# Exponentials of an attention score tile issued one PSUM bank at a time

### What does this kernel compute?

```python
q_bits = (np.einsum('bhsd,dk->bhsk', q, proj) > 0)
k_bits = (np.einsum('bhsd,dk->bhsk', k, proj) > 0)
mask = q_bucket[:, :, :, None] == k_bucket[:, :, None, :]
scores = scale * np.matmul(q, k.transpose(0, 1, 3, 2))
scores = np.where(mask, scores, -1000000000.0)
scores = scores - np.max(scores, axis=-1, keepdims=True)
attn = np.exp(scores)
attn = attn / (np.sum(attn, axis=-1, keepdims=True) + 1e-09)
return np.matmul(attn, v)
# then: soft mixture of experts, then
h = x @ w_in
g = h * (1.0 / (1.0 + np.exp(-1.702 * h)))
return g @ w_out
```

### What does the change do?

The exponential becomes two activations of 384 columns, one a bank, each with its own semaphore and its own row sum. The next scores of that bank pair go bank by bank, and each bank waits for its own half. The transposes still start after both halves. The two row sums are added when the denominator is formed.

```diff
-        row_sum = sb("row_sum", [P, 2, TILES])
+        row_sum = sb("row_sum", [P, 2, 2, TILES])
...
-            def scores(m, r, p):
+            def scores(m, r, p, before=None):
                 rows = slice(p * P, (p + 1) * P)
-                for a, b, used in ((stack_a1, stack_b1, P), (stack_a2, stack_b2, D + QUAD)):
-                    for c in range(2):
-                        cols = slice(c * HC, (c + 1) * HC)
+                for c in range(2):
+                    cols = slice(c * HC, (c + 1) * HC)
+                    if before is not None:
+                        pe.wait_ge((probs_left, probs_ready)[c], before + 1)
+                    for a, b, used in ((stack_a1, stack_b1, P), (stack_a2, stack_b2, D + QUAD)):
                         last = nc.tensor.matmul(s_ps[p % 2][:, c, :], a[r][0:used, rows], b[r][0:used, cols],
                                                 start=(a is stack_a1), stop=(a is stack_a2))
                 last.then_inc(scores_ready, 1)
...
-                    pe.wait_ge(probs_ready, m * TILES + p + 1)
                     if p + 2 < TILES or within(m, 1):
-                        scores(*target(m, r, k, p))
+                        scores(*target(m, r, k, p), m * TILES + p)
+                    else:
+                        pe.wait_ge(probs_ready, m * TILES + p + 1)
...
             def exps(m, r, p):
                 g = m * TILES + p
                 act.wait_ge(min_ready, g + 1)
-                nc.scalar.activation(probs[:, p % 2, :].rearrange("p (c s) -> p c s", c=2), s_ps[p % 2], ACT.Exp,
-                                     bias=exp_bias[:, r, p:p + 1], scale=exp_scale[:, r, p:p + 1],
-                                     accum_out=row_sum[:, r, p:p + 1]).then_inc(probs_ready, 1)
+                for c, done in enumerate((probs_left, probs_ready)):
+                    nc.scalar.activation(probs[:, p % 2, c * HC:(c + 1) * HC], s_ps[p % 2][:, c, :], ACT.Exp,
+                                         bias=exp_bias[:, r, p:p + 1], scale=exp_scale[:, r, p:p + 1],
+                                         accum_out=row_sum[:, r, c, p:p + 1]).then_inc(done, 1)
...
-                nc.vector.tensor_scalar(denom[:, :], row_sum[:, r, :], EPS, None, ALU.add).then_inc(stats, 1)
+                nc.vector.scalar_tensor_tensor(denom[:, :], row_sum[:, r, 0, :], EPS, row_sum[:, r, 1, :], ALU.add, ALU.add)\
+                    .then_inc(stats, 1)
```

More of the change, by code:

```diff
@@ L222, in kernel_program @@
         min_ready = sem("min_ready")
+        probs_left = sem("probs_left")
         probs_ready = sem("probs_ready")
```

### Where does the old version spend its time?

How to read it: one execution, slowest core, us unless ns; L and a number is a source line. 1 busy time by engine, 2 the same in 40 slices (tenths; PEclk the granted TensorE clock), 3 DMA queues, 4 the chain that set the end, 5 groups by cost and what they waited for, 6 DMA issues and landing times.

```text
span 433.7 us, 8307 instructions
## 1 busy us (share of the span) xinstructions
PE 426.5 (98%) x2999; PEld 317.7 (73%) x2999; DVE 277.2 (64%) x615; ACT 239.0 (55%) x481; POOL 132.0 (30%) x102
## 2 busy tenths in 40 slices
PE   9999999999999999999999999999999999999996
PEld 7777687677777776776766655368888888888885
DVE  3867776777667676677753621078985855666661
ACT  5877877878778787778774331158642322132121
POOL 2858755686557755586100000000000000000000
PEclk9999999999999999999999999999999999999999
DMA  4564554445535465347427799991000200020002
GB/s 172 169 229 139 192 196 121 174 134 189 189 116 165 161 191 158 138 142 279 138 97 267 263 379 398 403 391 38 0 2 7 91 0 2 1 97 2 0 0 98
DMA packets 28185, 64.28 MB, mean 148 GB/s; under 512 B 3072, under 2 KB 7168, under 8 KB 28160
## 3 DMA queue, kind: packets, MB, share of 16 engines
q1 hardware_dynamic: 28016, 63.55, 42.8%
q10 hardware_dynamic: 144, 0.39, 0.3%
HBM read 57.84 MB, written 3.15 MB: 141 GB/s over the span
## 4 chain that ended last, share of the span: by engine, by line
PE 95%; DVE 2%; ACT 2%; issue 0%; POOL 0%; ACTq 0%; POOLq 0%
PE ps L623 17%; PE ps L645 15%; PE ps L635 13%; PE ps L924 10%; PE ps L926 10%; PE ps L925 10%; PE ps L813 3%; PE ps L834 3%; PE ps L901 3%; PE ps L613 2%; PE ps L605 2%; DVE low_raw L1100 1%; ACT arena L951 1%; PE ps L654 1%; PE ps L695 1%; PE ps L888 1%
## 5 line engine op out<-in xcount | busy, mean ns | idle before, releaser
L1100 DVE TENSOR_REDUCE low_raw<-ps 128x1 f32<-128x768 f32 x96 | 91.5, 953 | 58.7 <-PE ps L623 58.0
L951 ACT ACTIVATE arena<-ps,exp_bias,exp_scale 128x768 f32<-128x768 f32 x96 | 95.2, 992 | 12.9 <-DVE exp_scale L1103 9.5
L623 PE MATMUL ps<-stack_b,stack_a 128*128 128x384 f32 (+1 forms) x380 | 91.5, 362 | 1.3 <-ACT arena L951 1.2
L945 ACT COPY arena<-ps 128x384 f32<-128x384 f32 x144 | 63.7, 477 | 34.2 <-PE ps L635 34.2
L623 PEld LDWEIGHTS ps<-stack_b,stack_a 128*128 128x128 f32 (+1 forms) x380 | 61.8, 189 | 25.1 <-ACT arena L951 23.7
L635 PE MATMUL ps<-const,arena 128*128 128x128 f32 x576 | 78.9, 272 | 0.4 <-ACT arena L945 0.3
L924 PE MATMUL ps<-w_high,g_high 128*128 128x512 f32 x192 | 74.8, 390 | 0.0
L926 PE MATMUL ps<-w_high,g_low 128*128 128x512 f32 x192 | 74.7, 389 | 0.0
L925 PE MATMUL ps<-w_low,g_high 128*128 128x512 f32 x192 | 74.7, 389 | 0.0
L635 PEld LDWEIGHTS ps<-const,arena 128*128 128x128 f32 x576 | 68.7, 140 | 4.5 <-ACT arena L951 0.5
L1069 ACT ACTIVATE arena<-ps 128x512 f32<-128x512 f32 x48 | 28.5, 599 | 75.1 <-PE ps L901 75.1
(11 more groups left out here) (135 smaller groups left out, 406.2 us busy)
## 6 DMA issues: line engine op xcount, KB each, us to landing
ring_lo<-in_moe_w SPq DMA_DIRECT2D x6, 2048.0 KB, 12.1
ring_lo<-in_moe_w SPq DMA_DIRECT2D x12, 1024.0 KB, 5.2
arena<-in_qk SPq DMA_DIRECT2D x31, 384.0 KB, 3.5
arena<-in_moe_w SPq DMA_DIRECT2D x3, 2048.0 KB, 8.4
arena<-in_v SPq DMA_DIRECT2D x16, 192.0 KB, 2.4
ring_lo<-in_moe_w_in SPq DMA_DIRECT2D x2, 1536.0 KB, 15.5
out<-ring_lo SPq DMA_DIRECT2D x12, 256.0 KB, 2.1
x_sb<-in_moe_w SPq DMA_DIRECT2D x2, 1024.0 KB, 6.7
```

Of the source, the lines that this page charges most:

```text
L623: last = nc.tensor.matmul(s_ps[p % 2][:, c, :], a[r][0:used, rows], b[r][0:used, cols], start=(a is stack_a1), stop=(a is stack_a2))
L945: nc.scalar.copy(probs_t[:, place(r, p), b * HALF:(b + 1) * HALF, :], ring[b].rearrange("p (a s) -> p a s", a=HALF)).then_inc(t_taken[b], 1)
L951: nc.scalar.activation(probs[:, p % 2, :].rearrange("p (c s) -> p c s", c=2), s_ps[p % 2], ACT.Exp, bias=exp_bias[:, r, p:p + 1], scale=ex ...
L1100: nc.vector.tensor_reduce(low, s_ps[p % 2], axis=AX.XY, op=ALU.min).then_inc(min_found, 1)
```

### What were the times without the change?

| what | value |
|---|---|
| median of 3 runs | 435.36 us (435.13 to 435.53) |
| the profiled execution: its time, its span | 435.5 us, 433.7 us |
| PE busy | 426.5 us, 98% of the span |
| PE weight loads (PEld) | 317.7 us, 73% |
| DVE busy | 277.2 us, 64% |
| ACT busy | 239.0 us, 55% |
| chain that ended last | PE 95%, DVE 2%, ACT 2% |
| of that chain: score matmuls, L623; exponential, L951 | 17%; 1% |
| attention stretch 65 to 110 us: PE, DVE, ACT busy | 45.0, 31.4, 34.4 of 45 us |
| granted TensorE clock | 1.00 |

### What was expected?

PE was taken to bound the kernel where the change acts. From 435.36 us, minus 0.6 (tile 0), minus 0.2 (start), plus 0.2 (last tiles), rounded, gave 434.8 us, range 434.1 to 436.2.

### Faster or slower?

Change in run time: +0.23%.

The kernel became slower: 436.13 us as the median of 12 runs (435.75 to 436.65), against 435.34 us of the kernel before in the same job. The ratio is 1.0023, with a 95% interval of 1.0015 to 1.0031, so the change costs 0.7 to 1.3 us, about 1.0 us (the medians alone differ by 0.79 us). The profiled execution took 435.83 us and its span is 433.9 us. The granted TensorE clock was 1.00 in the profiled executions before and after, its upper level of 2.4 GHz, so the clock plays no part.

A forecast was written before the change was run, and what follows sets the result against it.

The forecast's parts named there:

- a gain of 0.2 us in the first head: At the start of the kernel, where PE does wait for exponentials, another 0.2 us or so may be gained.
- PE bounds the middle of the attention: In a 45 us stretch of the attention PE is always busy, and each head takes 13.80 us.
- The price of a half, 0.59 us: On ACT, each half exponential takes about 0.59 us: 0.19 us more a tile, 18 us of ACT work in all.
- The longer ACT work fills idle time: ACT, busy 34.4 of 45 us, waits for PE or DVE in most steps, so added work mostly fills idle time.
- Tile 0 of each head gives back 0.04 us, 0.6 us in all: Tile 0's scores wait about 0.04 us a head for the exponential; an earlier first half removes this, 0.6 us over 16 heads.
- The last tile costs 0.2 us: At the last tiles of the attention the transposes wait for both halves, costing about 0.2 us.
- The way to the other side: Halves costing over 0.3 us extra a tile delay tile 5's copies and transposes 0.1 us a head: 436.9 us; slower, chance 0.18.

### Why was the prediction wrong?

The change was forecast as a gain of 0.6 us (434.8 us, from 435.36) and it is a loss of about 1.0 us (ratio 1.0023, interval 1.0015 to 1.0031). The main cause is that two half exponentials occupy ACT 1.32 us for a tile where the whole took 0.99 us, and the second half is ready 0.34 us later than the whole was, while the transposes still need both. The attention has 16 heads of six tiles each; in the step of a tile PE issues the scores of a later tile, bank by bank, and then transposes the exponential of this one. At the two ends of the attention PE waits for the exponential, and there this costs 0.42 + 0.32 = 0.74 us of the 1.03 us found between the traces. With whole exponentials put back at just these ends (8 of 96 tiles) the kernel took 435.62 us, ratio 1.0004 (0.9994 to 1.0013) to the one before, and by trace the first head and the last step were back to within 0.03 us of it.

The forecast was added up from three terms, a gain of 0.6 us at tile 0 of the heads, a gain of 0.2 us in the first head and a loss of 0.2 us at the last tile. Measured were a loss of 0.29 us over the heads between, a loss of 0.42 us in the first head and a loss of 0.32 us behind the last tile. The step that failed for both gains is the same: they were counted from when the left bank's scores may start, though the right bank's scores and the transposes behind them wait for the second half, which comes later.

- **PE bounds the middle of the attention: right.** It was busy in all 45 us of the stretch from 65 to 110 us, before and after. The list of waits laid 0.60 us of idle time of the weight loads, after the product with V, on the exponential. It stayed exactly 0.60 us in all seven kernels, with the exponential whole or in halves. In the kernel before, that exponential had been done for 1.54 us, and in the kernel after its second half for 1.20 us, so it isn't what these loads wait for.
- **The price of a half, 0.59 us: the term that was mis-sized.** It was taken from the length of a copy of 384 columns (477 ns) plus about 0.1 us for the sum, and gave 0.19 us more a tile. Measured from start to start a half takes 0.65 to 0.67 us, and a tile 0.33 us more; ACT's busy time rose by 25 us (239.0 to 264.2) and not by 18 us. The two kernels without row sums take it apart: a second activation costs 0.24 us, its row sum 0.1 us more. The rule in the Trainium skill, "ScalarE: Activation LUTs", under Rules for kernel authors, is to budget about 0.3 us for every activation with a pointer bias and about 0.83 ns an element. The traces agree roughly: 0.24 us for one more activation, and (0.89 - 0.565)/384 = 0.85 ns an element, where 0.89 us is the whole without a row sum and 0.565 us is half of the 1.13 us that the two halves take without theirs. By this figure of the Trainium skill a second activation is an estimated 0.3 us a tile; that this comes near the measured 0.33 us is in part luck, as 0.1 us of it is the second row sum.
- **The longer ACT work fills idle time: right in the middle, wrong in the first head.** ACT's busy time rose from 34.4 to 39.7 us in the 45 us from 65 us on, with no wait of PE that matters. In the first head no product with V gives ACT time. From 14 to 26 us ACT had stood idle before an exponential four times for 1.6 us in all. The halves of the seven tiles in that stretch ask for about 2.3 us more (7 x 0.33, an estimate), and after the change ACT stood idle once for 0.4 us. The prediction had a gain of 0.2 us there, because it asked only when the next scores could start. PE did the left bank's scores sooner and then stood for the second half, 0.29 to 0.36 us in five of the seven score blocks, and the stage took 17.44 us in place of 17.02 us.
- **Tile 0 of each head gives back 0.04 us, 0.6 us in all: the wait was real, the gain did not come.** With the row sums left out of the whole exponential the heads between took 0.62 us less, so there was that much to gain from an exponential that is ready sooner as a whole. With the halves the wait in front of the scores did go, from 0.77 to 0.72 us, but the score block grew from 0.64 to 0.74 us as its right bank waited for the second half. The next step was 0.06 us shorter, so the three together (transposes of tile 5, scores and transposes of tile 0) went from 2.33 to 2.32 us. A wait of 0.04 us can't be removed by a half that is 0.3 us sooner if the other half is 0.3 us later; it only moves to between the banks. The first half was ready 0.31 us sooner, where 0.4 us had been said.
- **The order of the score matmuls: a term that the sum lacked.** Going bank by bank alternates the operand of 128 rows with that of 96, and puts the two matmuls of one bank next to each other. With this alone in the kernel before, a head took 13.83 us in place of 13.80 us and the heads between 0.42 us more. The time of that kernel, ratio 1.0003 (0.9994 to 1.0012), is too coarse to show or to exclude it; the traces show it. With the row sums left out of both, the kernel with halves and bank order lost 0.38 us in the same stage. In the changed kernel the stage lost 0.29 us, so the early starts gave back about 0.13 us over the heads. The Trainium skill, "TensorE: Matmul & The Clock Gate", under LDWEIGHTS, says that a weight load's time goes by its columns and not its rows; the trace agrees, with 189 ns for 128 rows and 190 ns for 96. So the rows of a load don't explain the 0.005 us a block, and what does remains open.
- **The last tile costs 0.2 us: right in kind.** It was 0.32 us: PE stood 0.82 us for the last exponential in place of 0.49 us, again the size of the half.
- **The way to the other side** was said to be late copies of tile 5 holding up the transposes. The side was right and the way was not: PE met no wait for those copies in the middle heads. Its condition, halves that cost over 0.3 us extra, was met (0.33 us), and the 0.1 us a head that it drew from that did not come. How 436.9 us was added up is not said; 0.1 us in each of 16 heads would give 437.0 us.

That the per-bank waits work is seen from the kernel that has the halves but lets the scores wait for both: it took 442.48 us, about 7 us above the kernel before. The finer waits win back about 6 us of a price that the same change brings in.

### What carries over to other kernels?

Splitting an instruction to release its consumer sooner makes the last part later by the fixed cost of the extra instruction: here 0.33 us for a gain of 0.31 us on the first part. Read from this kernel alone, it pays only where a consumer can live on the first part for longer than that; a consumer that needs both (here the transposes, and the minimum over the row) decides at the ramp, at the tail, and wherever another engine is just in time. The one stage where the halves won is the first head without row sums, where the extra cost was 0.24 us a tile: 16.65 us against 16.79 us. Price an instruction from start to next start on its engine, not from another instruction's length, and look at first and last stages by themselves: a steady loop with slack says nothing of them, and here they held 0.74 us of 1.03 us.

### What was unexpected in the hardware?

A row sum holds ACT for about 0.1 us an activation (0.99 against 0.89 us from start to next start), while the accumulator's own record says 0.19 us; it overlaps the activation's tail.

In parts of the trace after, the records of ACT grow while their starts keep their distance; why is open. ACT in the first head of the kernel after:

```profile
25.17 0.82 ACT L956 ACTIVATE arena<-ps,exp_bias,exp_scale 128x384 f32<-128x384 f32 x1
...
25.83 0.81 ACT L956 ACTIVATE arena<-ps,exp_bias,exp_scale 128x384 f32<-128x384 f32 x1
```

The starts are 0.66 us apart, as elsewhere (0.65 to 0.67 us), though the lengths are 0.82 us here and 0.67 us elsewhere. So the mean of 677 ns on the page is not what a half costs.
